# Attention and two MLPs on one core: tile 1's attention steps placed behind tile 0's last sums, wide maxima, Gelus in their own banks, and an earlier last key chunk

### Which function is being tuned?

```python
# q (1, 12288, 128), kv (1, 384, 32, 128), w_sr (128, 128)
kv_pool = kv.reshape(B, H // 4, 4, W // 4, 4, C).mean(axis=(2, 4))
k = v = kv_pool.reshape(B, -1, C) @ w_sr            # 768 keys
s = (q @ k.transpose(0, 2, 1)) / np.sqrt(C)
a = np.exp(s - s.max(-1, keepdims=True))
x = (a / (a.sum(-1, keepdims=True) + 1e-09)) @ v
# first MLP, d_ff 2048
h = x @ moe_w_in
y = (np.maximum(h, 0) + alpha * np.minimum(h, 0)) @ moe_w_out
# second MLP, d_ff 2048
h = y @ moe2_w_in
out = (h * (1 / (1 + np.exp(-1.702 * h)))) @ moe2_w_out
```

### What was edited?

- Tile 1's six attention steps all stand behind tile 0's last down products instead of three within the chunks; the exponentials start at chunk 13 in place of 8, three of them after the chunk loop, and two of the six residues are taken after the division.
- Tile 1's maximum over its six score chunks is taken by two `tensor_reduce` over all six chunks, 256 tokens each, in place of five pairwise maxima of 512.
- In tile 0's second MLP the first six Gelus write back into their PSUM banks, and their high parts are all cast on ScalarE.
- The last key chunk is made and evicted ahead of tile 1's scores 2, and tile 0's scores against it come directly behind the fourth; tile 1's last two scores come later.
- The last kv chunk arrives and is pooled in two halves; half of the chunk before it is pooled on GpSimd by halving sums. Tile 0's down residues move from VectorE to GpSimd.
- In every tile the division makes `y_hi` straight from the product, then the quotient in its PSUM bank, then `y_lo` from it; the first two up-chunks of the second MLP do their four products with `y_hi` before the two with `y_lo`. The first MLP of tile 0 does the same with `x_hi` and `x_lo`.

```diff
...
@@ -63,10 +64,11 @@
     SUMS_AT = (5, 6, 7)
     MAX_AT = (11, 12, 13)
-    FIRST_EXP_AT = {8: 0, 9: 1, 10: 2, 12: 3, 13: 4, 15: 5}
-    FIRST_SUMS_AT = 5
+    FIRST_EXP_AT = {13: 0, 14: 1, 15: 2}
+    GELU_IN_BANK = 6
+    FIRST_SUMS_AT = 6
     DOWN_HI_AT = {0: 1, 2: 2, 3: 3}
-    DOWN_LO_AT = {1: 1, 3: 2, 4: 3}
+    FIRST_MAX_AT = (3, 4)
     W2_HI_AT = {1: (0,), 2: (1,), 4: (2,), 5: (3, 4), 6: (5,), 7: (6, 7)}
     MIX_AT = (6, 7, 8, 9)
...
@@ -268,8 +273,32 @@
         CASTS_ACT = len(CAST_ON_ACT)
         CASTS_DVE = CH - CASTS_ACT
-        def casts_before(f, on_act):
-            return sum((j in CAST_ON_ACT) == on_act for j in range(f))
+        FIRST_MORE = sum(j not in CAST_ON_ACT for j in range(GELU_IN_BANK))
+
+        def in_bank(t, f):
+            return first(t) and f < GELU_IN_BANK
+
+        def cast_on_act(t, f):
+            return f in CAST_ON_ACT or in_bank(t, f)
+
+        def casts(t, f, on_act):
+            done = sum(cast_on_act(t, j) == on_act for j in range(f + 1))
+            if first(t):
+                return done
+            return t * (CASTS_ACT if on_act else CASTS_DVE) + (FIRST_MORE if on_act else -FIRST_MORE) + done
+
+        def gelu_out(t, f):
+            return (ps_h if in_bank(t, f) else g_full)[:, f % RING, :]
+
+        def kv_parts(c):
+            if c < KV_CHUNKS - 1:
+                return [slice(0, span)]
+            return [slice(0, span // 2), slice(span // 2, span)]
+
+        FOLDED = KV_CHUNKS - 2
+
+        def dve_parts(c):
+            return [slice(0, span // 2)] if c == FOLDED else kv_parts(c)
         block = ctx.enter_context(nc.Block())
...
@@ -306,8 +335,9 @@
                 sp.dma_start(outT[:, bass.ds(t * TOK, TOK)], out_sb[:]).then_inc(out_stored, DMA)
             for c in range(KV_CHUNKS):
-                src = kvT[:, c * span:(c + 1) * span]
-                sp.dma_start(kv_slots[c], src).then_inc(kv_in[c], DMA)
+                for i, part in enumerate(kv_parts(c)):
+                    src = kvT[:, c * span + part.start:c * span + part.stop]
+                    sp.dma_start(kv_slots[c][:, part], src).then_inc(kv_in[c + i], DMA)
                 if c == 1:
                     sp.dma_start(q0_raw[:], qT[:, 0:TOK]).then_inc(q0_in, DMA)
...
@@ -357,6 +388,19 @@
                 nc.gpsimd.tensor_tensor(v_lo[:, c, :], v_full[:, c % 2, :], f32(v_hi[:, c, :]),
                                         ALU.subtract).then_inc(v_lo_made, 1)
+            def fold_windows():
+                src = kv_slots[FOLDED][:, span // 2:span].rearrange("p (k w) -> p k w", w=WINDOW)
+                pool.wait_ge(kv_in[FOLDED], DMA)
+                half, step = WINDOW // 2, 0
+                while half > 1:
+                    nc.gpsimd.tensor_tensor(src[:, :, 0:half], src[:, :, 0:half], src[:, :, half:2 * half],
+                                            ALU.add).then_inc(pool_folded, 1)
+                    half, step = half // 2, step + 1
+                    pool.wait_ge(pool_folded, step)
+                keys = slice(FOLDED * KV_KEYS + KV_KEYS // 2, (FOLDED + 1) * KV_KEYS)
+                nc.gpsimd.tensor_tensor(pooled[:, keys].rearrange("p (k o) -> p k o", o=1), src[:, :, 0:1], src[:, :, 1:2],
+                                        ALU.add).then_inc(pool_pooled, 1)
+
             def scale_rows(src, factors, dst, i):
                 chunks = CH // PIECES
...
@@ -398,6 +442,11 @@
             def first_down_weighed(i):
                 pool.wait_ge(down0_scaled, i + 1)
                 scale_rows(w_raw[1], one_less, w_raw[1], i).then_inc(down0_weighed, 1)
+
+            def first_down_lo(i):
+                pool.wait_ge(down0_hi_made, i + 1)
+                nc.gpsimd.tensor_tensor(down_lo[0][:, piece(i)], w_raw[1][:, piece(i)], f32(down_hi[0][:, piece(i)]),
+                                        ALU.subtract).then_inc(down0_lo_made, 1)
...
@@ -428,17 +478,22 @@
             for i in range(PIECES):
                 first_down_alpha(i)
                 first_down_weighed(i)
-                if i >= 1:
+                if 1 <= i < PIECES - 1:
                     first_up_lo(i)
+            first_down_lo(0)
+            first_up_lo(PIECES - 1)
+            first_down_lo(1)
             second_up_lo(0)
+            first_down_lo(2)
             second_up_lo(1)
-            subtract_max(0)
+            first_down_lo(3)
             second_up_lo(2)
             second_up_lo(3)
+            second_down_lo(0)
+            subtract_max(0)
             queries_lo(2)
-            second_down_lo(0)
+            sum_exponentials(0)
             second_down_lo(1)
-            sum_exponentials(0)
             second_down_lo(2)
             second_down_lo(3)
...
@@ -529,11 +584,11 @@
             def gelu(t, f):
                 act.wait_ge(up_done, t * UPS + (CH + f + 1))
-                nc.scalar.activation(g_full[:, f % RING, :], ps_h[:, f % RING, :],
-                                     ACT.Gelu_apprx_sigmoid).then_inc(act_done, 1)
-                if f in CAST_ON_ACT:
-                    act.wait_ge(act_done, t * UPS + (CH + f + 1))
-                    nc.scalar.copy(g_hi[:, f % RING, :], g_full[:, f % RING, :]).then_inc(act_cast, 1)
+                nc.scalar.activation(gelu_out(t, f), ps_h[:, f % RING, :], ACT.Gelu_apprx_sigmoid).then_inc(act_done, 1)
+
+            def gelu_hi(t, f):
+                act.wait_ge(act_done, t * UPS + (CH + f + 1))
+                nc.scalar.copy(g_hi[:, f % RING, :], gelu_out(t, f)).then_inc(act_cast, 1)
             def attended_hi(u):
...
@@ -563,11 +618,18 @@
                         exponentials_hi(t, exp_at[f])
                     if first(t):
                         first_tile_weights(f)
+                for c in range(len(exp_at), KC if attend else 0):
+                    exponentials(t, c)
+                    exponentials_hi(t, c)
                 nc.scalar.activation(warm_out[:], warm[:], ACT.Gelu_apprx_sigmoid)
                 for f in range(CH):
                     gelu(t, f)
-                    if score and f in SCORES_AT:
+                    if score and f in SCORES_AT and not first(t):
+                        scores_to_sbuf(t + 1, SCORES_AT[f])
+                    if cast_on_act(t, f):
+                        gelu_hi(t, f)
+                    if score and f in SCORES_AT and first(t):
                         scores_to_sbuf(t + 1, SCORES_AT[f])
                     if attend and f == ATTENDED_AT:
...
@@ -592,19 +654,21 @@
             scores_to_sbuf(0, 0)
             scores_to_sbuf(0, 1)
             keys_values_hi(4)
+            keys_values_hi(KC - 1)
             scores_to_sbuf(0, 2)
-            keys_values_hi(KC - 1)
+            first_up_hi(0)
             scores_to_sbuf(0, 3)
-            first_up_hi(0)
+            first_up_hi(1)
             scores_to_sbuf(0, 4)
-            for i in range(1, PIECES):
-                first_up_hi(i)
             max_to_sbuf()
-            scores_to_sbuf(0, KC - 1)
+            first_up_hi(2)
             for c in range(KC):
                 first_exponentials(c)
                 first_exponentials_hi(c)
+                if c == 0:
+                    scores_to_sbuf(0, KC - 1)
             first_down_hi(0)
+            first_up_hi(3)
             attended_hi(0)
             for f in range(LAG):
...
@@ -643,11 +707,17 @@
                 nc.vector.tensor_reduce(col_max[:], ps_x[:].rearrange("p (b k) -> p b k", b=BLOCKS), AX.X,
                                         ALU.max).then_inc(col_max_done, 1)
+            def wide_max(h):
+                dve.wait_ge(scores_out, KC)
+                half = slice(h * TOK // 2, (h + 1) * TOK // 2)
+                nc.vector.tensor_reduce(running_max[:, half], s_sb[:, :, half].rearrange("p c n -> p n c"), AX.X,
+                                        ALU.max).then_inc(wide_max_done, 1)
+
             def chunk_max(b, c):
                 dve.wait_ge(scores_out, b * KC + (c + 1))
                 if c > 1:
-                    dve.wait_ge(chunk_max_done, b * (KC - 1) + (c - 1))
+                    dve.wait_ge(chunk_max_done, (b - 1) * (KC - 1) + (c - 1))
                 nc.vector.tensor_tensor(running_max[:], s_sb[:, 0, :] if c == 1 else running_max[:], s_sb[:, c, :],
                                         ALU.max).then_inc(chunk_max_done, 1)
...
@@ -727,24 +799,19 @@
                 nc.vector.tensor_tensor(a_lo[:, c % A_RING, :], s_sb[:, c, :], f32(a_hi[:, c % A_RING, :]),
                                         ALU.subtract).then_inc(a_split, 1)
-            def first_down_lo(i):
-                dve.wait_ge(down0_hi_made, i + 1)
-                nc.vector.tensor_tensor(down_lo[0][:, piece(i)], w_raw[1][:, piece(i)], f32(down_hi[0][:, piece(i)]),
-                                        ALU.subtract).then_inc(down0_lo_made, 1)
-
             def relu_lo(t, f):
                 dve.wait_ge(act_done, t * UPS + (f + 1))
...
             def gelu_parts(t, f):
-                if f in CAST_ON_ACT:
```

(127 more changed lines are left out.)

### What does the profiler show before the change?

How to read it: one execution, slowest core, us unless ns; L and a number is a source line. 1 busy time by engine, 2 the same in 40 slices (tenths; PEclk the granted TensorE clock), 3 DMA queues, 4 the chain that set the end, 5 groups by cost and what they waited for, 6 DMA issues and landing times.

```text
span 1298.8 us, 19668 instructions
## 1 busy us (share of the span) xinstructions
PE 1284.1 (99%) x5657; PEld 1054.1 (81%) x5657; DVE 984.5 (76%) x1740; ACT 909.0 (70%) x1574; POOL 412.6 (32%) x319
## 2 busy tenths in 40 slices
PE   7999999999999999999999999999999999999998
PEld 5778888888888888888888888888888888888886
DVE  6897877867778778687787786877867868778765
ACT  5767777777667776777777767777777667776765
POOL 4645224053151340522504315224053151340400
PEclk9999999999999999999999999999999999999999
DMA  9000000001000000000000100001001000000000
GB/s 380 20 17 25 25 8 32 16 16 32 8 24 24 8 32 8 24 24 16 24 24 8 32 8 24 24 8 32 16 16 32 8 24 24 8 24 8 17 17 9
DMA packets 17935, 36.81 MB, mean 28 GB/s; under 512 B 3456, under 2 KB 3584, under 8 KB 17280
## 3 DMA queue, kind: packets, MB, share of 16 engines
q1 hardware_dynamic: 17632, 36.54, 8.5%
q10 hardware_dynamic: 288, 0.07, 0.0%
HBM read 30.22 MB, written 6.39 MB: 28 GB/s over the span
## 4 chain that ended last, share of the span: by engine, by line
PE 97%; DVE 2%; DMA 1%; SPq 0%; ACT 0%; issue 0%; DVEq 0%
PE ps_y L848 14%; PE ps_y L844 14%; PE ps_y L845 14%; PE ps_h L848 13%; PE ps_h L844 13%; PE ps_h L845 13%; PE ps_x L848 2%; PE ps_s L844 2%; PE ps_x L844 2%; PE ps_x L845 2%; PE ps_s L848 2%; PE ps_s L845 2%; DMA down_full<-kvT 1%; PE ps_y L903 0%; SPq L310 0%; DVE running_max L651 0%
## 5 line engine op out<-in xcount | busy, mean ns | idle before, releaser
L737 DVE SCALAR_TENSOR_TENSOR g_lo<-ps_h,g_hi 128x512 fp32r<-128x512 f32 x384 | 262.6, 689 | 189.0 <-ACT g_hi L528 183.7
L380 POOL TENSOR_TENSOR s_sb<-s_sb,max_sb 128x512 f32<-128x512 f32 x138 | 178.4, 1328 | 685.4 <-DMA max_sb<-max_row 685.4
L532 ACT ACTIVATE g_full<-ps_h 128x512 f32<-128x512 f32 x384 | 229.8, 599 | 189.5 <-PE ps_h L848 178.8
L528 ACT ACTIVATE g_hi<-ps_h 128x512 fp32r<-128x512 f32 x384 | 226.3, 596 | 152.3 <-PE ps_h L848 151.8
L848 PE MATMUL ps_y<-g_lo,down_hi 128*128 128x512 f32 x768 | 299.1, 389 | 2.2 <-DVE g_lo L737 2.2
L844 PE MATMUL ps_y<-g_hi,down_hi 128*128 128x512 f32 x768 | 299.0, 389 | 0.0
L845 PE MATMUL ps_y<-g_hi,down_lo 128*128 128x512 f32 x768 | 298.7, 389 | 0.0
L747 DVE TENSOR_TENSOR g_lo<-g_full,g_hi 128x512 fp32r<-128x512 f32 x384 | 264.8, 695 | 42.3 <-ACT g_hi L536 35.7
L848 PEld LDWEIGHTS ps_y<-g_lo,down_hi 128*128 128x128 f32 x768 | 144.2, 188 | 33.2 <-DVE g_lo L737 3.1
L845 PEld LDWEIGHTS ps_y<-g_hi,down_lo 128*128 128x128 f32 x768 | 144.2, 188 | 30.0
L392 POOL TENSOR_TENSOR exp_sum<-exp_sum,s_sb 128x512 f32<-128x512 f32 x92 | 140.1, 1523 | 89.4 <-ACT s_sb L509 88.8
(11 more groups left out here) (172 smaller groups left out, 1717.5 us busy)
## 6 DMA issues: line engine op xcount, KB each, us to landing
inv_sb<-inv_row SPq DMA_DIRECT2D x24, 256.0 KB, 3.1
outT<-out_sb SPq DMA_DIRECT2D x24, 256.0 KB, 2.0
q_raw<-qT SPq DMA_DIRECT2D x23, 256.0 KB, 2.7
max_sb<-max_row SPq DMA_DIRECT2D x23, 256.0 KB, 3.1
w_raw<-kvT SPq DMA_DIRECT2D x4, 512.0 KB, 5.4
kv_raw<-kvT SPq DMA_DIRECT2D x4, 512.0 KB, 11.7
g_full<-kvT SPq DMA_DIRECT2D x2, 512.0 KB, 7.7
down_full<-kvT SPq DMA_DIRECT2D x2, 512.0 KB, 9.4
```

The source lines that it names most:

```text
L380: nc.gpsimd.tensor_tensor(s_sb[:, c, :], s_sb[:, c, :], max_sb[:], ALU.subtract).then_inc(diff_done, 1)
L528: nc.scalar.activation(g_hi[:, f % RING, :], ps_h[:, f % RING, :], ACT.Relu).then_inc(act_done, 1)
L532: nc.scalar.activation(g_full[:, f % RING, :], ps_h[:, f % RING, :], ACT.Gelu_apprx_sigmoid).then_inc(act_done, 1)
L737: nc.vector.scalar_tensor_tensor(g_lo[:, f % RING, :], ps_h[:, f % RING, :], 0.0, f32(g_hi[:, f % RING, :]), ALU.max, ALU.subtract).then_i ...
```

### How fast was the old version?

| | |
|---|---|
| time before, median of 3 | 1300.89 us (1300.68 to 1301.03) |
| profiled execution, its own time | 1300.55 us |
| its span | 1298.8 us |
| PE busy | 1284.1 us (99%) |
| DVE busy | 984.5 us (76%) |
| ACT busy | 909.0 us (70%) |
| POOL busy | 412.6 us (32%) |
| granted TensorE clock, whole span | 1.00 |

### What happened to the run time?

Run time stayed within half a per cent, up by 0.38%.

The changed kernel takes 1305.93 us (median of 7, 1304.81 to 1306.48) against 1301.02 us before (1300.68 to 1301.21): a ratio of 1.0038, 95% interval 1.0026 to 1.0049. The prediction was 1297.3 us. The spread of the changed kernel is wider because TensorE's granted clock, averaged over an execution, lies between 0.995 and 0.998 in it, where it is 1.00 in most executions of the kernel before.

The account below looks back on a forecast made before the run. The prediction held that gains come almost wholly in the first 80 us and the last tile's division: 2.0 + 0.6 + 0.7 + 0.3 = 3.6 us, so 1300.9 becomes 1297.3 us, range 1295.6 to 1299.6.

Parts of the forecast that it names:

- In the loop tiles moved work is worth nothing: Between the first 80 us and the last tile's division: the matrix engine waits for nothing, so moved work gains nothing.
- About 2.0 of the 2.2 us of waits for g_lo come back: Behind tile 0's attention: three residues moved to GpSimd and two wide reductions for five maxima win about 2.0 us.
- At tile 0's division six attention steps cover the waits, 0.6 us won: Tile 0's division: six steps instead of three cover waits of 0.3 and 0.9 us; late residues leave 0.6 us.
- The front wins 0.7 us, the filling products give some back: Ahead of tile 0's maximum: earlier last keys shorten the chain; 0.7 us counted, since filling products can give some back.
- The last tile's division wins 0.3 us: Last tile: y_hi comes one cast earlier but y_lo needs one pass more; 0.3 us won.
- The other side, 1301.5 us: First 80 us: strided wide reductions and late GpSimd stall some 2 us, 1301.5 us; within 0.2% had 0.25, slower 0.05.

### Why was the prediction wrong?

The main cause of the slowdown is that tile 1's six attention steps, placed behind tile 0's last down products, make VectorE take six residues of the exponentials (a_lo) and the division in one row while GpSimd works in SBUF beside it. Put alone on the kernel before, the placement makes 1308.02 us out of 1300.66. Undone in the changed kernel (with an earlier copy of tile 1's last scores, and GpSimd's differences earlier), the time is 1297.79 us, against 1304.61 us with the earlier copy alone. In the changed kernel each residue takes 1.46 instead of 0.70 us, because GpSimd, which sums the same tile's exponentials, runs at the same time. Keeping GpSimd off for those microseconds, by the order of its work alone, took 4.4 us away (1303.15 to 1298.75 us), the half clock behind the waits included. With GpSimd off and two of the residues taken earlier, the place behind the loop costs only 1.0 us more than the place among the chunks (1298.75 against 1297.79 us). So it is the row of residues beside a working GpSimd that costs, and not the place by itself.

- *In the loop tiles moved work is worth nothing.* Right. When the second MLP of tile 0 began, the changed kernel was 5.9 us late, and 5.4 us when the last tile came to its division; in the tiles between, no new wait over 0.3 us stands.
- *About 2.0 of the 2.2 us of waits for g_lo come back, the residues of the activations behind tile 0's attention.* Mis-sized: the wait is still 1.5 us. I held two wide reductions for cheaper than five pairwise maxima, but took no duration for them. They take 2.95 us each, and alone on the kernel before they added about 0.9 us, with a new wait of 1.1 us for x_lo, the residue of the first MLP's input, and 0.5 us less for g_lo (the ratio's interval still holds 1). I also named three down residues where all four move.
- *At tile 0's division six attention steps cover the waits, 0.6 us won.* This is the step that failed, and it failed in sign. The waits for y_hi and y_lo, the second MLP's input, did go. I wrote that the last exponentials and residues may hold the last attention step, and priced that at about half a microsecond. It cost 3.5 to 4.2 us of waits, at four of the six steps with the earlier copy, and 1.1 us of half clock. The trace before had the hint: there four of the six residues took 0.95 to 1.8 us while GpSimd was working, and with three steps interleaved that stayed hidden.
- *The front wins 0.7 us, the filling products give some back.* The chain into the maximum did become 0.8 us shorter. But the copy of tile 1's last scores went behind the first exponential, the filling products (six products whose results nothing reads) wait for it, and TensorE stood 2.4 us instead of 0.7; the products behind ran 0.43 us apart instead of 0.23. Tile 0's first up-product came 1.7 us later than before (40.71 against 39.00 us), where I counted a gain. With the copy put ahead again it came at 38.58 us, and the kernel took 1304.61 instead of 1305.93 us. The front's own part alone, with the early copy, took 1300.33 against 1300.89 us, which its interval doesn't settle.
- *The last tile's division wins 0.3 us.* About right: waits of 1.24 us became 0.79 plus 0.25. The new division alone on the kernel before gave no measurable gain (1300.65 against 1300.70 us): the waits at tile 0's division went too, but TensorE came earlier to two residues that read both inputs from SBUF beside GpSimd, and waited 0.9 us for them.
- *The other side, 1301.5 us.* It named wide reductions in front of x_lo, and GpSimd late with tile 1's differences. The differences did begin 5.5 us later. The reduction does stand in front of x_lo, but in the changed kernel it had ended before x_lo's input came, since TensorE was late already; with the copy put ahead it cost 0.6 us. The rival left out the clock and the doubled residues, and so stayed 4.4 us short.

From the changed kernel to the best one tried, the steps are 1.3 us for the copy, 1.5 us for two residues taken earlier, 4.4 us for GpSimd kept off, and 1.0 us for going back among the chunks; the last kernel is 3.1 us under the kernel before. Together this is 5.0 us, and 4.9 are measured. That they fit is so by construction, as they are steps along one chain of kernels; each holds only in this order and to about 0.3 us, since the kernels ran on different chips. How much of the 6.8 us between 1304.61 and 1297.79 us is GpSimd's order, which had to move with the attention, wasn't tried at the place among the chunks. Nor were the Gelus in their banks and the down residues on GpSimd tried alone, so which parts make the 3.1 us stays open.

### What carries over to other kernels?

Before moving work behind a barrier, list what every engine must do between the barrier's two sides, and price each operation as it runs beside its neighbours at that hour, not by its best row: VectorE's residues, with two SBUF inputs beside a busy GpSimd, took 1.46 us here instead of 0.70. A wait that nothing fills can cost more than itself: here the slower products behind a wait of 2.1 us cost 1.1 us on top. And a part that seems to lose alone (the wide maxima, 0.9 us) may win in company (0.6 us), though the intervals settle neither, so a bundle is better taken apart in both directions.

### What did the runs show of the hardware that was not expected?

- With one of its two inputs in PSUM, a VectorE residue of 128x512 took 0.69 us beside a working GpSimd (y_lo, and the g_lo of the banks); with both in SBUF the same residues took 1.65 and 1.68 us. This is what the new division and the Gelus in their banks win.
- Three VectorE operations on 32x16 elements took 0.55 us with GpSimd idle and 3.44 us with GpSimd busy, as copies and as two-input maxima alike (3.46 us).
- TensorE's granted clock fell to 0.50 behind waits of 2.4 us and 2.1 us in the changed kernel, but not in every execution behind the first: in two other kernels with the same 2.4 us wait the profiled execution stayed at 1.00 there. The changed kernel's times differ by 1.7 us between executions for that reason, as far as the mean clocks (0.995 to 0.998) show it.
- A reduction over six chunks that lie 2 KB apart took 2.95 us for 1536 elements per partition, 1.9 ns each; the pooling reductions over neighbouring elements took 1.22 us for 1024, 1.2 ns each. That the step between elements is the cause is argued, not shown.
